# Second softmax of a packed attention: its layout turned on VectorE in 32 by 32 blocks, in place of TensorE's transposes

**Profiler page.** The page is one execution under the profiler, slowest core; times in us unless marked ns, Lnnn a source line. Parts: engine busy times, 40 slices in busy tenths (PEclk is TensorE's granted clock), DMA queues, the critical chain, the costliest instruction groups (busy, mean ns, idle before and its releaser), DMA issues.

```text
span 1488.5 us, 26411 instructions
## 1 busy us (share of the span) xinstructions
PE 1463.9 (98%) x10232; PEld 1310.3 (88%) x10232; DVE 850.7 (57%) x1593; ACT 783.4 (53%) x1608; POOL 782.1 (53%) x836
## 2 busy tenths in 40 slices
PE   5999999999999999999999999999999999999999
PEld 3888898989889898998988989898898889898887
DVE  3898777879878786988633433342352343334222
ACT  3655545454544545445455654565564565546554
POOL 2667776666666665777545434344343343343342
PEclk9999999999999999999999999999999999999999
DMA  8778999889888887796564354354345336334341
GB/s 307 263 274 300 330 314 294 273 252 327 258 285 282 284 292 245 248 315 218 166 222 135 128 184 136 113 184 147 101 136 197 100 108 225 100 127 164 99 142 50
DMA packets 162765, 309.75 MB, mean 208 GB/s; under 512 B 14161, under 2 KB 102225, under 8 KB 162641
## 3 DMA queue, kind: packets, MB, share of 16 engines
q0 software_dynamic: 48240, 163.34, 33.9%
q1 hardware_dynamic: 114400, 144.72, 29.0%
HBM read 263.45 MB, written 44.56 MB: 207 GB/s over the span
## 4 chain that ended last, share of the span: by engine, by line
PE 95%; DVE 3%; ACT 1%; DMA 1%; issue 0%; SPq 0%; DVEq 0%; ACTq 0%
PE bank L577 88%; PE bank L661 3%; DVE yl_raw L997 1%; PE bank L628 1%; PE bank L611 1%; PE bank L591 1%; PE bank L638 1%; PE bank L649 1%; PE bank L600 1%; DMA k_in<-kT 0%; DVE xl L1057 0%; DVE g_lo L977 0%; DVE yl_raw L983 0%; DVE x L1016 0%; DVE yl_raw L987 0%
## 5 line engine op out<-in xcount | busy, mean ns | idle before, releaser
L1193 POOL TENSOR_TENSOR g3l<-g3l_raw,g3h 128x384 fp32r<-128x384 f32 x192 | 198.9, 1036 | 430.0 <-ACT g3h L897 429.7
L1068 DVE TENSOR_TENSOR total<-bank,kept 128x384 f32<-128x384 f32 x192 | 107.0, 557 | 468.7 <-PE bank L577 242.7
L1148 POOL TENSOR_TENSOR yl<-yl_raw,yh 128x576 fp32r<-128x576 f32 x168 | 243.5, 1450 | 135.9 <-ACT yh L839 135.1
L577 PE MATMUL bank<-yh,wy 128*128 128x288 f32 x1344 | 304.5, 302 | 2.3 <-DVE x L1008 1.3
L577 PEld LDWEIGHTS bank<-yh,wy 128*128 128x128 f32 x1344 | 224.6, 188 | 29.5 <-issue 27.9
L577 PE MATMUL bank<-a_hi,g_hi 128*128 128x288 f32 x768 | 230.1, 300 | 3.7 <-DVE a_lo L1041 1.9
L577 PE MATMUL bank<-wo3h,g3l 128*128 128x512 f32 x576 | 227.8, 396 | 0.0
L577 PE MATMUL bank<-xh,wi_lo 128*128 128x384 f32 x672 | 227.4, 338 | 0.0
L577 PE MATMUL bank<-xh,wi_hi 128*128 128x384 f32 x672 | 227.3, 338 | 0.0
L577 PE MATMUL bank<-wo3h,g3h 128*128 128x512 f32 x576 | 226.9, 394 | 0.0
L577 PE MATMUL bank<-xl,wi_hi 128*128 128x384 f32 x672 | 226.9, 338 | 0.0
(11 more groups left out here) (98 smaller groups left out, 2617.5 us busy)
## 6 DMA issues: line engine op xcount, KB each, us to landing
wy<-wy_scratch POOLq DMA_DIRECT2D x147, 512.0 KB, 5.1
w_raw<-w_gate SPq DMA_DIRECT2D x48, 512.0 KB, 4.9
w_raw<-w_val SPq DMA_DIRECT2D x48, 512.0 KB, 6.4
wi_hi<-w_scratch POOLq DMA_DIRECT2D x47, 512.0 KB, 4.0
wi_lo<-w_scratch POOLq DMA_DIRECT2D x47, 512.0 KB, 4.7
wi_hi<-w_scratch POOLq DMA_DIRECT2D x47, 384.0 KB, 5.5
wi_lo<-w_scratch POOLq DMA_DIRECT2D x47, 384.0 KB, 6.0
wy_scratch<-wy SPq DMA_DIRECT2D x21, 512.0 KB, 6.4
```

The lines of the kernel that those rows point to most:

```text
L577: done = e.matmul(out, a, b, start=first and c == 0, stop=last and c == n - 1, skip_group_check=again)
L1068: e.tensor_tensor(total[t % 2][:, :], sums[k != 1][:, 0:TT], kept[(0, 2, 1, 3)[k]][:, :], ALU.add).then_inc(sems["sum"], 1)
L1148: e.tensor_tensor(yl[c][:, :, :], y[c][:, :, :], yh[c][:, :, :].bitcast(F32), ALU.subtract).then_inc(sems["yl"], 1)
L1193: e.tensor_tensor(gl[t % GR][:, :], ramp_raw[t % GR][:, :], gh[t % GR][:, :].bitcast(F32), ALU.subtract).then_inc(sems["gl"], 1)
```

**Starting point.**

| | before |
|---|---|
| time, median of 3 | 1489.02 us |
| the profiled execution's own time | 1490.39 us |
| its span | 1488.5 us |
| TensorE busy (matmuls) | 1463.9 us, 98% |
| VectorE busy | 850.7 us, 57% |
| ScalarE busy | 783.4 us, 53% |
| GpSimd busy | 782.1 us, 53% |
| chain of waits that ended last | PE 95%, DVE 3%, ACT 1%, DMA 1% |

**Task.**

```python
B, H, S, D, n_pack = 8, 8, 576, 64, 32
def sm_attn(qq, kk, vv):
    s = scale * np.matmul(qq, kk.transpose(0, 1, 3, 2))
    s = s - np.max(s, axis=-1, keepdims=True)
    a = np.exp(s)
    a = a / (np.sum(a, axis=-1, keepdims=True) + 1e-09)
    return np.matmul(a, vv)
p_packed = sm_attn(p, k, v)            # 32 packed tokens per head
out = sm_attn(q, p_packed, p_packed)   # 576 tokens, softmax over the 32
x = out.transpose(0, 2, 1, 3).reshape(B * S, H * D)
g = x @ w_gate
x = (g / (1 + np.exp(-g)) * (x @ w_val)) @ w_out      # gated layer
h = x @ w_in                                          # second layer
g = np.where(h >= 1, h, np.where(h <= -1, 0, (h + 1) ** 2 / 4))
return g @ w_out2
```

**Change tried.** The second scores are turned by VectorE, straight from their banks, 32 by 32 blocks at a time: 128 by 288 elements (`bank`) into `a2`, where a block then has 32 tokens on the partitions and 32 packed tokens of one head in a row (`tokens_up`). The softmax works in two halves of 288 tokens rather than in three groups of 256, 256 and 64 tokens (each tile of 128 by 576 elements). VectorE turns the weights into `a_raw` in the same way (`tokens_down`). TensorE's 20 transposes of a batch, ScalarE's four copies of the scores and three of the weights, and the six banks that they rotated through are gone. The steps sit at other slots. The first batch's weights now also pass through `a_raw` and `cut_a`.

```diff
@@ class Order, head
-        stage("back", 0, 0)
+        put("tokens_up", 0, 0), put("center2", 0, 0), put("exp2", 0, 0)
+        put("tokens_up", 0, 1), put("norm2", 0, 0)
         put("mix_wy", 0, 0), put("mix_wy", 0, 1)
-        stage("exp2", 0, 0), stage("back", 0, 1)
-        stage("exp2", 0, 1), stage("norm2", 0, 0), stage("norm2", 0, 1)
+        put("center2", 0, 1)
         self.build()
-        stage("back", 0, 2), stage("turn2", 0, 0), stage("exp2", 0, 2), put("cut_a", 0, 0)
-        stage("norm2", 0, 2), stage("turn2", 0, 1)
-        put("cut_a", 0, 1)
+        put("exp2", 0, 1), put("tokens_down", 0, 0), put("cut_a", 0, 0)
+        put("norm2", 0, 1), put("tokens_down", 0, 1), put("cut_a", 0, 1)
@@ class Order, plan
-                                  (6, "pack_T", 0), (7, "scores2", 0), (8, "scores2", 1), (10, "back", 0),
-                                  (11, "exp2", 0), (12, "norm2", 0), (14, "back", 1), (14, "turn2", 0), (15, "exp2", 1),
-                                  (16, "norm2", 1), (16, "back", 2), (17, "exp2", 2), (18, "norm2", 2),
-                                  (18, "turn2", 1), (20, "turn2", 2)):
+                                  (6, "pack_T", 0), (8, "scores2", 0), (10, "scores2", 1), (13, "exp2", 0), (17, "exp2", 1)):
...
-            at[19].append(("cut_a", x, 0))
-            at[21].append(("cut_a", x, 1))
+            at[17].append(("cut_a", x, 0))
+            at[22].append(("cut_a", x, 1))
...
-            at[0][:0] = ("turn2", 0, 2), ("cut_a", 0, 2)
...
+        if r < B - 1:
+            for slot, name, h in ((8, "tokens_up", 0), (10, "tokens_up", 1), (12, "center2", 0), (14, "norm2", 0),
+                                  (15, "tokens_down", 0), (16, "center2", 1), (18, "norm2", 1), (20, "tokens_down", 1)):
+                at[slot].append((name, r + 1, h))
@@ tensor
-                            done = e.transpose(ps[:, to:to + P], s2T[par][:, at:at + P], ident[:, :])
...
-                            done = e.transpose(ps[:, to:to + P], a[:, of:of + P], ident[:, :])
@@ scalar
-                        e.activation(s2T[par][:, h * HALF:(h + 1) * HALF], bank[(j + par) % NBANK][:, 0:HALF], ACT.Copy
...
-                    e.activation(to[x % 2][:, :, at:min(at + n * P, S)], turned, ACT.Copy).then_inc(sems[done], 1)
@@ vector
-                elif name == "back":
...
+                elif name == "tokens_up":
+                    x, h = args
+                    k = 2 * x + h
+                    q.wait_ge("at_kept", 2 * k - 2)
+                    q.wait_ge("s2", k + 1)
+                    for par in range(2):
+                        e.transpose(a2[h][:, par * NSQ:(par + 1) * NSQ, :].rearrange("p b m -> p (b m)"),
+                                    bank[(scored_in[k] + par) % NBANK][:, 0:HALF]).then_inc(sems["tokens_up"], 1)
+                elif name == "center2":
+                    x, h = args
+                    k, stat = 2 * x + h, stat2[h]
+                    q.wait_ge("tokens_up", 2 * k + 2)
+                    q.wait_ge("a_ready", k - 1)
+                    e.tensor_reduce(stat[:, 0, 0:2 * NSQ], a2[h][:, :, :], AX.X, ALU.max).then_inc(sems["max2"], 1)
                     q.wait_ge("max2", k + 1)
-                    e.tensor_tensor(a2[k % 3][:, 0:n * H, :], scores,
-                                    stat[:, 0, :, None].broadcast_to([P, n * H, M]), ALU.subtract
+                    e.tensor_tensor(a2[h][:, :, :], a2[h][:, :, :],
+                                    stat[:, 0, 0:2 * NSQ, None].broadcast_to([P, 2 * NSQ, M]), ALU.subtract
                                     ).then_inc(sems["centered2"], 1)
...
+                elif name == "tokens_down":
+                    x, h = args
+                    k = 2 * x + h
+                    q.wait_ge("gate_val", 2 * SLOTS * (x - 1))
+                    q.wait_ge("a_ready", k + 1)
+                    for par in range(2):
+                        e.transpose(a_raw[x % 2][:, par, h * HALF:(h + 1) * HALF],
+                                    a2[h][:, par * NSQ:(par + 1) * NSQ, :].rearrange("p b m -> p (b m)")
+                                    ).then_inc(sems["at_kept"], 1)
```

More of the change, by code:

```diff
@@ L33 @@
 NBANK = 4
-GROUPS = -(-KT // 2)
+SQ = 32
+NSQ = HALF // SQ
 OVER = S - P
@@ L92, in stage @@
     def stage(self, name, x, g=0):
-        k, k2 = 2 * x + g, GROUPS * x + g
+        k = 2 * x + g
         banks = {
@@ L98, in stage @@
             "pack_T": (("pp_ready", x + 1),),
-            "scores2": (("s2_kept", 2 * k + 1), ("s2_kept", 2 * k + 2)),
-            "back": (("centered2", k2 + 1),),
-            "turn2": (("a_lo", k2 + 1),) if x == 0 else (("at_kept", k2 + 1 - GROUPS),),
+            "scores2": (("tokens_up", 2 * k + 1), ("tokens_up", 2 * k + 2)),
         }
@@ L246, in round @@
         at, behind = self.plan(r), self.behind(r)
-        banked = ("scores1", "soft1", "exp1", "turn1", "recip1", "pack", "pack_T", "scores2", "back", "exp2", "norm2", "turn2")
+        banked = ("scores1", "soft1", "exp1", "turn1", "recip1", "pack", "pack_T", "scores2")
         for slot in range(SLOTS):
@@ L362, in ramp @@
             self.unit(q, k)
-SEMS = ("s1 s1_kept max1 exp1 recip1 turned1 w_kept pack packed pack_T pp_ready s2 s2_kept back max2 centered2 exp2 "
-        "recip2 a_ready turned2 at_kept built g_hi g_lo a_hi a_lo gate_val tanh silu y_ready "
+SEMS = ("s1 s1_kept max1 exp1 recip1 turned1 w_kept pack packed pack_T pp_ready s2 tokens_up max2 centered2 exp2 "
+        "recip2 a_ready at_kept built g_hi g_lo a_hi a_lo gate_val tanh silu y_ready "
         "mixed_y yh yl product_y kept_y sum_y const k_in0 k_in1 q_in0 q_in1 p_in0 p_in1 v_in w_raw0 w_raw1 x3_0 x3_1 x3_2 "
@@ L410, in program @@
         wi_raw = right("wi_raw", [P, 2, KM, P], F32, two)
-        a2 = [right(f"a2{n}", [P, 2 * H, M], F32, two) for n in range(2)]
+        two.enter_context(nc.sbuf_tensor("upper_gap", [P, 4 * H * M], F32, side="right"))
         x3 = [right(f"x3_{n}", [P, KM, HALF], F32, two) for n in range(3)]
@@ L419, in program @@
         wT = [right(f"wT{n}", [P, KT, P], F32, two) for n in range(2)]
-        s2T = [right(f"s2T{n}", [P, S], F32, two) for n in range(2)]
-        a2.append(right("a22", [P, 2 * H, M], F32, two))
+        a2 = [right(f"a2{n}", [P, 2 * NSQ, M], F32, two) for n in range(2)]
         ident = sb("ident", [P, P], F32, one)
@@ L426, in program @@
         stat1 = ring("stat1", 2, [P, 8], F32, one)
-        stat2 = ring("stat2", 3, [P, 3, 2 * H], F32, one)
+        stat2 = ring("stat2", 2, [P, 3, 24], F32, one)
         w_raw = ring("w_raw", 2, [P, NP, 2, BC], F32, one)
@@ L465, in program @@
             tiles.append(x)
-        turned_in = [j for name, *_, j in order.steps if name == "turn2"]
+        scored_in = [j for name, *_, j in order.steps if name == "scores2"]
         last = order.last_banks % NBANK
@@ L555, in attention_done @@
             q.wait_ge("turned1", 4 * B)
[L556 to L561, removed]
+            q.wait_ge("at_kept", 4 * B)
         def tensor(e):
@@ L630, in tensor @@
                     done.then_inc(sems["s2"], 1)
-                elif name == "back":
[L632 to L637, removed]
-                            done = e.transpose(ps[:, to:to + P], s2T[par][:, at:at + P], ident[:, :])
[L639 to L648, removed]
-                            done = e.transpose(ps[:, to:to + P], a[:, of:of + P], ident[:, :])
-                    done.then_inc(sems["turned2"], 1)
                 elif name == "build":
@@ L672, in tensor @@
                         ps = take(j + w)
-                        q.wait_ge("a_lo", GROUPS + HALVES * (r - 1) + n + 1 if r else 2 + n)
+                        q.wait_ge("a_lo", HALVES * r + n + 1)
                         q.wait_ge("g_lo", 2 * i + 2)
@@ L776, in scalar @@
                                      ).then_inc(sems["w_kept"], 1)
-                elif name == "scores2":
+                elif name == "exp2":
                     x, h = args
-                    q.wait_ge("back", GROUPS * x)
-                    q.wait_ge("s2", 2 * x + h + 1)
-                    for par in range(2):
-                        e.activation(s2T[par][:, h * HALF:(h + 1) * HALF], bank[(j + par) % NBANK][:, 0:HALF], ACT.Copy
[L783 to L799, removed]
-                    e.activation(to[x % 2][:, :, at:min(at + n * P, S)], turned, ACT.Copy).then_inc(sems[done], 1)
+                    q.wait_ge("centered2", 2 * x + h + 1)
+                    e.activation(a2[h][:, :, :], a2[h][:, :, :], ACT.Exp, scale=SCALE).then_inc(sems["exp2"], 1)
                 elif name == "cut_wy":
@@ L818, in scalar @@
                                      ).then_inc(sems["g_hi"], 1)
-                elif name == "cut_a" and args[0]:
+                elif name == "cut_a":
                     x, n = args
                     q.wait_ge("gate_val", 2 * SLOTS * (x - 1))
-                    q.wait_ge("at_kept", GROUPS * (x - 1) + 2 + n)
```

(34 more changed lines are left out.)

**After the run.** Run time went up by 0.82%.

The changed kernel takes 1501.22 us (median of 4, 1498.69 to 1501.41), against 1488.45 us for the kernel before on the same chip: a ratio of 1.0082, 95% interval 1.0065 to 1.0100, so it is slower by 12.8 us. The profiled execution took 1501.41 us, with a span of 1499.3 us. The times in this document leave out two executions in a slower state of the chip, one of the kernel before (2880.97 us) and one of the third experiment (1582.39 us).

A forecast was written before the change was run, and what follows sets the result against it. The prediction took TensorE to bound the kernel: 1489 less 15.4 us for transposes, less 1.5 in the head, plus 1.5 for stalls, gave 1473.6, say 1474 us, between 1468 and 1482.

The forecast's parts named there:

- TensorE bounds the rounds: Middle of the gated rounds: TensorE busy 89.99 of 90 us, so work leaving its queue shortens the kernel unless another engine holds it.
- The 20 transposes are worth 2.2 us a batch, 15.4 us in all: TensorE in the rounds: groups of 4, 4 and 2, twice a batch; 0.44 us per group of 4, seven batches.
- In the head, waiting for 288 tokens rather than 512 brings 1 to 2 us: First batch: the gated stage's first matmul, which waited for VectorE until 30.60, starts 1 to 2 us sooner.
- A 32 by 32 block turn of 128 by 288 elements costs 0.45 us: VectorE: eight turns a batch, each priced like a 288-element instruction reading a bank, 3.6 us together.
- The subtraction, now from SBUF, takes up to 1.30 us: VectorE's subtraction reads 576 elements from SBUF, where such instructions were said to take up to 1.30 us.
- The other engines stall TensorE by 1 to 2 us over all rounds: Rounds: in-order VectorE waits for GpSimd's product only a slot behind it; 1 to 2 us taken off for stalls.
- The strongest way to the other side: Slots 11 to 16: turns at twice the price stall TensorE 3 us in seven rounds, about 1493 us; slower had chance 0.07.

The follow-up runs named there:

- the third experiment: The changed kernel with GpSimd's product one slot later and a second maximum in place of the subtraction, scores not centred: 1492.25 us, ratio 1.0024 to the kernel before.

**Why the prediction was wrong.**

I forecast 1474 us, faster by 15; the kernel became 12.8 us slower. The main cause: with the transposes gone TensorE reaches the product of slot 16 about 1.0 us sooner, and GpSimd's low part of `y`, which it needs there, is ready about 2.2 us later. The softmax's sums and GpSimd's product of the first half now stand in slot 14, and the product, which waits 3.13 us for VectorE's reciprocal, is ahead of the low part in GpSimd's queue. VectorE's fold, which frees a bank for the same product, is only 0.24 us later than before, but for the earlier TensorE that too is too late. TensorE waits 1.78 us in slot 16 of each of rounds 2 to 6. With those sums and that product moved three slots on, and nothing left out, the kernel took 1490.96 us in place of 1501.22, and these waits were gone. Rounds 0 and 1 lost 7.3 us, much of it in other waits; the largest, 3.3 us in round 1, stands behind a subtraction of 4.28 us on VectorE.

- *TensorE bounds the rounds.* Right: it was busy for 89.99 us of 90, so a new wait of TensorE has no idle time to hide in.
- *The 20 transposes are worth 2.2 us a batch, 15.4 us in all.* About right in size. With the sums moved, rounds 2 to 5 took 1.6 us less than before the change, and with the subtraction also replaced by an instruction that isn't held, 2.1 us less. Each still had a new wait of 0.34 us; without it that would be 2.0 and 2.5 us.
- *In the head, waiting for 288 tokens rather than 512 brings 1 to 2 us.* Right at the first matmul of the gated stage, 29.18 us against 30.60. By the start of round 1 it was lost: TensorE, idle for 7.25 us before that matmul, ran at a granted clock of 0.58 between 31 and 40 us, against 0.78 before. Filling the idle time with 56 transposes brought no gain in the timed runs (1503.59 us in place of 1501.22), so this is seen and not shown to cost.
- *A 32 by 32 block turn of 128 by 288 elements costs 0.45 us.* Right: 0.46 us from a bank, 0.45 us from SBUF. VectorE's busy time in the middle stretch rose from 72.06 to 73.61 us. I forecast about 75.
- *The subtraction, now from SBUF, takes up to 1.30 us.* Mis-sized, and misread: 1.30 us is the mean of 48 such instructions in the kernel before, not their most, and single ones of them took 3.01 us behind two GpSimd instructions. The subtraction took 0.76 us with GpSimd idle, and 2.77 us in the mean and 4.28 us at worst with GpSimd at work. The worst one, in round 1, is followed by a wait of 3.3 us and a fall of the clock. With an instruction of 0.75 us in its place, a second maximum, the kernel took 1488.0 us, 13.2 less. That doesn't make the hold a cost of the change alone: over rounds 2 to 6 the subtractions took 9.1 us more than before, and the mixings of `y`, held in their place before, 14.4 us less. The Trainium skill's "SBUF — State Buffer" page, section "Who interferes with whom", says that a VectorE instruction with two SBUF inputs contends with a GpSimd instruction that reads SBUF, and that the ports they share are an exclusive lock. The trace agrees: the subtraction that started at 346.57 ended at 349.43, behind GpSimd's two instructions that ended at 348.81. By the same section a reduction never contends on this chip, and in the trace the second maximum kept its 0.75 us.
- *The other engines stall TensorE by 1 to 2 us over all rounds.* This is the step that failed. TensorE's waits grew by 18.1 us between 40 us and the end of the gated stage. On top came three falls of the clock behind such waits, 1.7 us each, 5.1 us. I had a clue, that VectorE now waits for GpSimd's product a slot behind it, and looked at it from the wrong side: it was GpSimd that stood 3.13 us for VectorE, with TensorE's next operand behind in its queue. I summed VectorE's load over 90 us, where it has 16 us to spare after the change, and never looked at slots 13 to 15, where the mixing of `y`, the folds and now the sums fall together.
- *The strongest way to the other side.* My case for a slower kernel was that turns at twice the price hold banks and stall TensorE 3 us a round in slots 11 to 16, for 1493 us. The size was near, 23.2 us of waits and falls over seven rounds, and so was the place of the repeated wait, slot 16. Its ground was wrong: the turns took what I had priced.

The sum as it came out, on the traces: 15.4 and 1.4 us gained; 18.1 us of waits, 5.1 us of falls and about 2.5 us of half clock in the head lost (9.4 us at half clock behind the first gated matmul, against 4.4 before; an estimate). That leaves 8.9 us of loss where the spans differ by 10.8. A wait of 1.02 us for VectorE at 34.56 us, which the kernel before didn't have, lies ahead of the stretch counted here; the last 0.9 us isn't assigned.

What stays open: the place of the sums and the held subtraction overlap as causes. Moving the sums gave 10.3 us, replacing the subtraction 13.2, both together 17.0, so their shares can't be told apart by adding. That TensorE's earlier arrival is part of the cause is read from the timelines; no run changed it alone. Rounds 0 and 1 kept waits that neither edit removed, and why wasn't tested; the best of these kernels (1484.21 us, with both edits) is 10 us above my forecast, and most of that is there.

**What to carry to other kernels.**

When the engine that bounds a stage loses work, its deadlines for the others move forward by as much: look up, for each wait with little to spare, when the operand is ready and when it is wanted, and redo both. An in-order queue turns one engine's wait into a delay of everything behind it, so a step that waits for a third engine shouldn't stand ahead of an operand of the bounding one. And where two releases end close together, moving one shows the other: in this case moving GpSimd's product alone gave nothing that could be told from noise (1498.96 us against 1501.22), also because GpSimd, now at work beside VectorE, held two of its instructions for 0.9 us more. Moving the sums and the product together gave 10 us.

**What the runs showed of the hardware.**

- VectorE's subtraction with both operands in SBUF waited through more than one GpSimd instruction: 4.28 us in round 1, while GpSimd ran two low parts of 1.4 us and two DMA issues one behind the other.
- In the kernel before, a mixing of `y` with both operands in SBUF took 3.01 us behind the same kind of GpSimd work, and 0.75 us at best. A row of the groups view hides this: its mean was 1.30 us.
- A wait of 1.78 us on TensorE was followed by a fall of the granted clock to half in two of five rounds that were alike otherwise. In the profiled execution it cost 1.7 us, as much as the wait. With GpSimd's product one slot later, five waits of 1.75 us had no fall behind them.
- A kernel's executions don't sort by their mean granted clock. With the second maximum, three at 1.000 took 1487.75, 1487.97 and 1489.65 us, four at 0.998 took 1487.74 to 1488.02, and three at 0.994 and 0.995 took 1488.36 to 1489.88. What the clock in the head and the falls cost a timed execution isn't settled by these runs.
